# TensorE's steady work as pairs of 64-row products in a fused convolution and two-MLP kernel

### Which function is being tuned?

```python
def _attn_ref(x, weight):            # x (2, 4096, 192), weight (8, 7)
    w = softmax(weight)              # over the 7 taps
    x_pad = zeros(6 tokens) ahead of x
    out = np.einsum('hk,bskhg->bshg', w, windows_of_7(x_pad))

def _moe_ref(x, w_in, w_out):        # (8192,192) (192,2048) (2048,192)
    h = x @ w_in
    return np.maximum(0.01 * h, h) @ w_out

def _moe2_ref(x, w_in, w_out, a, b):
    h = x @ w_in
    P = a[0] + a[1] * h + a[2] * h**2 + a[3] * h**3
    Q = 1.0 + np.abs(b[0]) * np.abs(h) + np.abs(b[1]) * h**2
    return (P / (Q + 1e-06)) @ w_out
```

### Which lines change?

From step 2 to the end of the steady steps every product contracts 64 rows instead of 128. Two are issued side by side, one on the upper and one on the lower rows, into different PSUM banks: the two hidden tiles of a pair in an up projection, the two MLPs in a down projection. Each bank takes its other row half in a second pass, behind a semaphore of the first. The fifth term of an up projection is done for one row half alone; the operand for it on the other rows is a copy (`xs_again`) that ScalarE makes once per block and MLP. The convolution and the transposes are cut the same way. On VectorE the residue always follows its product in the same step; ScalarE takes the first power before the slope, and the reciprocal is parted in two. The steps at which the second input is split and the output leaves have moved by one, and GpSimd's denominator no longer waits for the previous residue. The buffer `fold` gives way to `xs_again`.

```diff
+ROWS_FROM = 2
+AHEAD, LATE = 2, (8, 10)
-CONV_AT, XT_AT, SPLIT_AT, FOLD_AT, OUT_AT = 7, 6, 7, 1, 2
+CONV_AT, XT_AT, SPLIT_AT, FOLD_AT, OUT_AT = 7, 6, 7, 2, 3
...
             def denominator(n):
                 pool.wait_ge(s_slope, n + 1)
-                if n < TAIL:
-                    wait(pool, s_res, n)
...
+            def x2_again(c):
+
+                act.wait_ge(s_x2_hi, c + 1)
+                nc.scalar.activation(xs_again[DR:P, :], xs[1][0:DR, 2, :].bitcast(F32), ACT.Copy).then_inc(s_x2_again, 1)
+
+            def xt_again(c):
+
+                act.wait_ge(s_xt_hi, 2 * c + 2)
+                nc.scalar.activation(xs_again[0:DR, :], xs[0][DR:P, 2, :].bitcast(F32), ACT.Copy).then_inc(s_xt_again, 1)
...
                 if n >= 0:
                     absolute(n)
+                if n > 0 and runs(conv_block(n), BLOCKS) and n != CONV_2:
+                    copy_conv(conv_block(n))
                 if phase == XT_AT and n > -LEAD and runs(m0 // STEPS, BLOCKS):
                     split_xt(m0 // STEPS)
+                if n >= 0:
+                    first_power(n)
+                if phase == XT_AT and n > -LEAD and runs(m0 // STEPS, BLOCKS):
+                    xt_again(m0 // STEPS)
                 if phase == OUT_AT and runs(o0, BLOCKS):
                     out_copies(o0)
-                if n >= 2 and phase != CONV_AT:
+                if n >= 0:
                     slope(n)
...
                 if n >= 0:
-                    reciprocal(n)
-                if phase == FOLD_AT and runs(o0, BLOCKS):
-                    out_leaves(o0)
+                    inverse_root(n)
+                if ends_block(n):
+                    split_x2((n + 2) // STEPS)
+                if n >= 0:
+                    square(n)
...
                     product(n)
-                    if phase != XT_AT - 1 or n == TAIL - 1:
-                        residue(n)
+                    residue(n)
...
+            def up_row_term(m, pair0, dst, rows, half, j):
+
+                here = half_rows(rows)
+                f = 2 * (pair0 % STEPS) + half
+                x_part = xs_again[here, :] if j == 4 and rows == m else xs[m][here, (0, 0, 1, 2, 2)[j], :]
+                return T.matmul(dst[:, half, :], wa[m][here, (0, 1, 0, 2, 3)[j], f * P:(f + 1) * P], x_part,
+                                start=(j == 0 and rows == half), stop=(j == 3 and rows != half))
+
+            def up_rows_first(m, pair0, dst, ready, done):
+
+                for j in range(5):
+                    ready(j)
+                    up_row_term(m, pair0, dst, 0, 0, j)
+                    last = up_row_term(m, pair0, dst, 1, 1, j)
+                last.then_inc(done, 1)
+
+            def up_rows_second(m, pair0, dst, first, count, done):
+
+                pe.wait_ge(first, count)
+                for j in range(4):
+                    up_row_term(m, pair0, dst, 1, 0, j)
+                    last = up_row_term(m, pair0, dst, 0, 1, j)
+                last.then_inc(done, 1)
...
+            def down_first(n, begin, end):
+
+                k2, k1 = n - LAG2, n + LEAD - LAG1
+                for j in range(begin, end):
...
+                    down_term(1, k2, 0, j, k2 % STEPS == 0)
+                    last = down_term(0, k1, 1, j, k1 % STEPS == 0)
+                    if j in (5, 9):
+                        last.then_inc(s_down_first, 1)
+
+            def down_second(n, begin, end):
+
+                k2, k1 = n - LAG2, n + LEAD - LAG1
+                for j in range(begin, end):
+                    if j in (0, 6):
+                        pe.wait_ge(s_down_first, 2 * (n - ROWS_FROM) + (1 if j == 0 else 2))
+                    last_2 = down_term(1, k2, 1, j, False)
+                    last_1 = down_term(0, k1, 0, j, False)
...
+                if by_rows:
+                    if n > ROWS_FROM:
+                        down_second(n - 1, *LATE)
+                    up_rows_second(1, n, hidden_2(n), s_h2_first, n - ROWS_FROM + 1, s_h2)
...
+                    for first in (True, False):
+                        if convolves:
+                            convolve_by_rows(conv_block(n), first)
+                        if transposes:
+                            transpose_x_by_rows(m0 // STEPS, first)
+                        if leaves:
+                            transpose_out_by_rows(o0, first)
+                        if transposes or leaves:
+                            down_first(n, 0 if first else AHEAD, AHEAD if first else 10)
+                    if convolves:
+                        down_first(n, 0, 10)
...
+                    up_rows_first(0, m0, hidden_1(n), lambda j: x1_ready(m0, j), s_h1_first)
+                    if special:
+                        down_second(n, 0, AHEAD)
+                    else:
+                        down_first(n, 0, AHEAD)
+                    up_rows_second(0, m0, hidden_1(n), s_h1_first, n - ROWS_FROM + 1, s_h1)
+                    if special:
+                        down_second(n, AHEAD, LATE[0])
+                    else:
+                        down_first(n, AHEAD, 10)
+                        down_second(n, 0, LATE[0])
```

More of the change, by code:

```diff
@@ L263, in conv_block, with ends_block @@
             return (n + LEAD + STEPS + XT_AT - CONV_AT) // STEPS if n % STEPS == CONV_AT else -1
+        def ends_block(n):
+            return n % STEPS == SPLIT_AT - 1 and 0 < (n + 2) // STEPS < BLOCKS - 1
         def staged(k):
@@ L568, in tail @@
                     split_x2(c)
-                    reciprocal(TAIL)
+                    inverse_root(TAIL)
+                    square(TAIL)
                     absolute(TAIL + 1)
@@ L767, in step @@
                 o0 = (n - STEPS - FOLD_AT) // STEPS
-                if phase == SPLIT_AT and runs((n + 1) // STEPS, BLOCKS):
-                    split_x2((n + 1) // STEPS)
-                if phase == XT_AT and n > -LEAD and runs(m0 // STEPS, BLOCKS):
+                if n == -1:
+                    split_x2(0)
+                if phase == XT_AT and -LEAD < n < 0:
                     split_xt(m0 // STEPS)
-                if phase == XT_AT and runs(n - 1, PAIRS):
-                    residue(n - 1)
                 if conv_block(n) == 1:
@@ L778, in step @@
                                            ALU.mult, ALU.max).then_inc(s_coef, 1)
-                if runs(n, PAIRS):
+                if n >= 0:
                     polynomial(n)
[L781 to L787, removed]
+                leaky_lo(m0)
+                for j in range(*split_with(m0)):
+                    split_lo(j)
+                if phase == FOLD_AT - 1 and runs((n + 1 - STEPS - FOLD_AT) // STEPS, BLOCKS):
+                    out_moves((n + 1 - STEPS - FOLD_AT) // STEPS)
+                if ends_block(n):
+                    split_x2((n + 2) // STEPS)
+                if n >= 0:
                     quotient_hi(n)
+                if phase == XT_AT - 1 and n > 0 and runs((m0 + 1) // STEPS, BLOCKS):
+                    split_xt((m0 + 1) // STEPS)
+                if n >= 0:
                     product(n)
-                    if phase != XT_AT - 1 or n == TAIL - 1:
-                        residue(n)
+                    residue(n)
             def tail(n):
@@ L888, in transpose_out, with convolve_by_rows @@
                 last.then_inc(s_ot, 1)
+            def convolve_by_rows(c, first):
+                if first:
+                    pe.wait_ge(s_x, 16 * (4 * c + 3))
+                else:
+                    pe.wait_ge(s_conv_first, c - FIRST_CONV_BY_ROWS + 1)
+                for h in range(HEADS):
+                    for rows in range(2):
+                        half = rows if first else 1 - rows
+                        here = slice(rows * DR, CROWS if rows else DR)
+                        g = half * HEADS + h
+                        last = T.matmul(conv_ps(c, half)[:, h], band[here, g, 0:CT], x_tok[here, :, g * G:(g + 1) * G],
+                                        start=first and h == 0, stop=not first, skip_group_check=True)
+                last.then_inc(s_conv_first if first else s_conv, 1)
@@ new lines, in transpose_x_by_rows @@
+            def transpose_x_by_rows(c, first):
+                if first:
+                    pe.wait_ge(s_conv_a, c + 1)
+                    pe.wait_ge(s_conv_b, c - 1)
+                else:
+                    pe.wait_ge(s_xt_first, c - FIRST_XT_BY_ROWS + 1)
+                for j, begin in enumerate(CFIRST):
+                    for rows in range(2):
+                        bank = rows if first else 1 - rows
+                        here = slice(rows * DR, CT if rows else DR)
+                        count = CT - DR if rows else DR
+                        start = COLS - CT - begin + rows * DR
+                        last = T.transpose(front_ps(c)[:, bank, start:start + count],
+                                           conv_sb[here, j, 0:P] if bank == 0 else conv_sb[here, j, D - P:D],
+                                           eye[here, here])
```

(38 more changed lines are left out.)

124 lines of the change are left out of this document (91 added, 33 removed).

### What does the profiler show before the change?

One profiled execution on the slowest core, in us unless ns is written; L12 is line 12 of the kernel. 1 busy time (PEld: TensorE's weight loads), 2 busy tenths in 40 slices (PEclk: granted clock), 3 DMA queues, 4 the chain that ended last, 5 costly groups with the idle time before them and its releaser, 6 DMA issues.

```text
span 1260.0 us, 15048 instructions
## 1 busy us (share of the span) xinstructions
PE 1240.5 (98%) x5856; PEld 1031.4 (82%) x5856; DVE 1039.0 (82%) x911; ACT 1042.8 (83%) x1026; POOL 612.7 (49%) x270
## 2 busy tenths in 40 slices
PE   8999999999999999999999999999999999999987
PEld 7888888888888888888888888888888888878866
DVE  6678888887887888878788888878878888787898
ACT  6788888888888888888888888888888888888886
POOL 0054554455455445444545544554554454455575
PEclk9999999999999999999999999999999999999989
DMA  9200000000000000000000000000000000000000
GB/s 212 64 14 1 21 7 1 26 1 27 1 1 27 1 26 2 1 26 1 27 1 18 10 1 26 1 27 1 1 27 1 27 1 1 14 1 14 1 1 25
DMA packets 24147, 21.37 MB, mean 17 GB/s; under 512 B 1715, under 2 KB 22797, under 8 KB 24077
## 3 DMA queue, kind: packets, MB, share of 16 engines
q1 hardware_dynamic: 23933, 20.32, 6.0%
q10 hardware_dynamic: 144, 0.10, 0.0%
HBM read 14.12 MB, written 6.29 MB: 16 GB/s over the span
## 4 chain that ended last, share of the span: by engine, by line
PE 94%; DVE 4%; ACT 1%; issue 1%; DMA 1%; SPq 0%; DVEq 0%
PE h L916 44%; PE acc L938 9%; PE acc L939 9%; PE acc L945 9%; PE acc L955 9%; PE acc L956 9%; PE h L858 2%; PE h L874 1%; DVE hi L730 1%; PE h L886 1%; PE acc L916 1%; PE h L885 1%; DMA pol<-in_moe_w_in 1%; DVE den L736 0%; DVE den L742 0%
## 5 line engine op out<-in xcount | busy, mean ns | idle before, releaser
L916 PE MATMUL h<-xs,wa 128*128 128x512 f32 x2520 | 602.2, 390 | 5.0 <-DVE pol L742 2.2
L410 POOL TENSOR_TENSOR den<-den,rec 128x1024 f32<-128x1024 f32 x123 | 297.1, 2416 | 626.2 <-DVE den L742 413.7
L916 PEld LDWEIGHTS h<-xs,wa 128*128 128x128 f32 x2520 | 471.3, 188 | 107.9 <-DVE pol L750 4.9
L415 POOL TENSOR_TENSOR lo<-den,rec 128x1024 fp32r<-128x1024 f32 x122 | 294.8, 2417 | 0.0
L730 DVE SCALAR_TENSOR_TENSOR hi<-pol,coef_a,rec 128x1024 fp32r<-128x1024 f32 x118 | 151.5, 1284 | 117.2 <-issue 75.4
L938 PE MATMUL acc<-hi,wb 128*128 128x512 f32 x496 | 197.3, 398 | 1.6 <-DVE hi L730 1.6
L955 PE MATMUL acc<-lo,wb 128*128 128x512 f32 x496 | 193.4, 390 | 0.7 <-POOL lo L415 0.7
L939 PE MATMUL acc<-hi,wb 128*128 128x512 f32 x496 | 193.3, 390 | 0.0
L956 PE MATMUL acc<-lo,wb 128*128 128x512 f32 x496 | 193.1, 389 | 0.0
L491 ACT ACTIVATE rec<-h 128x1024 f32<-128x1024 f32 x123 | 126.4, 1027 | 75.8 <-PE h L916 75.8
L756 DVE TENSOR_TENSOR lo<-h,hi 128x1024 fp32r<-128x1024 f32 x127 | 155.0, 1220 | 35.7 <-ACT hi L552 34.4
(11 more groups left out here) (136 smaller groups left out, 1017.8 us busy)
## 6 DMA issues: line engine op xcount, KB each, us to landing
out<-out_tok SPq DMA_DIRECT2D x15, 384.0 KB, 2.8
spare<-in_x SPq DMA_DIRECT2D x16, 247.5 KB
rec<-in_moe_w_out SPq DMA_DIRECT2D x4, 384.0 KB, 10.4
spare<-in_x SPq DMA_DIRECT2D x16, 82.5 KB
spare<-in_x SPq DMA_DIRECT2D x16, 78.0 KB
pol<-in_moe_w_out SPq DMA_DIRECT2D x3, 384.0 KB, 9.8
den<-in_moe_w_in SPq DMA_DIRECT2D x2, 512.0 KB, 10.5
rec<-in_moe_w_in SPq DMA_DIRECT2D x4, 256.0 KB, 9.9
```

The costliest lines, as they stand in the source:

```text
L410: nc.gpsimd.tensor_tensor(den_of(n)[:, :], den_of(n)[:, :], rec_of(n)[:, :], ALU.mult).then_inc(s_den, 1)
L415: nc.gpsimd.tensor_tensor(lo2[n % 2][:, :], den_of(n)[:, :], rec_of(n)[:, :], ALU.mult).then_inc(s_lo2, 1)
L916: return T.matmul(dst[:, half, :], lhs, xs[m][:, part, :], start=(j == 0), stop=(j == 4))
```

### What were the times without the change?

| what | value |
|---|---|
| median of 3 runs | 1261.08 us (1260.04 to 1263.06) |
| profiled execution, span | 1260.0 us |
| PE busy | 1240.5 us (98%), 5856 matmuls |
| DVE busy | 1039.0 us (82%) |
| ACT busy | 1042.8 us (83%) |
| POOL busy | 612.7 us (49%) |
| chain that ended last | PE 94%, DVE 4%, ACT 1% |

### Faster or slower?

Change in run time: +2.2%.

The kernel takes 1288.72 us (median of 4 runs, 1286.75 to 1290.32) against 1262.07 us before on the same chip: the ratio is 1.0216, with a 95% interval of 1.0196 to 1.0236. It is slower by about 27 us.

What follows compares the result with a forecast made beforehand. TensorE, busy all 200.00 us between 500 and 700 us, was taken to bound the kernel. Saving 0.45 us in 116 steps, 53 us, gave 1208 us; 10 us given back made 1218 us, range 1196 to 1268.

Steps and rivals of the forecast that it cites:

- TensorE bounds the kernel: Stretch from 500 to 700 us: TensorE busy all 200.00 us at clock 1.00, ScalarE 167.83, VectorE 165.54, GpSimd 100.25.
- A pair takes as long as one full product: TensorE's steps: two half products on disjoint rows and different banks take 0.2265 us, so 38 pairs take 8.61 us.
- The convolution was to keep its time: Convolution on TensorE: as many pairs as it had products, so still 1.64 us per block.
- halves in series: TensorE's half products: without any overlap the kernel would take near 2100 us; slower in any way had chance 0.17.
- The gain of 53 us: TensorE's steps: 0.45 us less in each of 116 of the 128 steps, all on the path.
- Around the convolution, split and output copies I expect waits of about 0.7 us per block: Steps with extra work: these waits and a little overhead per pair give back 10 us together.
- 1208: Whole kernel: the time in us after the 53 us saved, before anything is given back.
- The 10 us: Whole kernel: time given back by waits of about 0.7 us per block and a little overhead per pair.
- ScalarE at 90% of the shorter step: ScalarE's work per step rises from 7.6 to about 7.8 us with two new copies per block, against 8.61.
- the residue now stands ahead of the next polynomial: VectorE's order: noted beside denominator, reciprocal and quotient coming 1.25 us later; no time given for the residue.

Runs made afterwards that it cites:

- the third: The kernel after, with VectorE's residue of a pair moved behind the next pair's polynomial: 1234.22 us, ratio 0.9786.

### Why was the prediction wrong?

It forecast 1218 us (1196 to 1268), and the kernel takes 1288.72. The main cause is the new order on the other engines. In three steps of a block, work that waits for TensorE (two splits on VectorE, the first MLP's activation on ScalarE) stands ahead of the second MLP's quotient or product, these and the residue stand ahead of the next polynomial on VectorE, and TensorE waits for that polynomial. With only the residue moved behind the next polynomial, the changed kernel took 1234.2 us instead of 1288.7, and TensorE's waits for the polynomial fell from 44.5 to 1.2 us. The residue's place as such is not new: in the kernel before it stood ahead of the next polynomial too, in seven of eight steps. New are the eighth step and what now stands ahead of the quotient.

**TensorE bounds the kernel: right before, and no longer after.** Its busy time between 500 and 700 us went from 200.00 to 190.46 us.

**A pair takes as long as one full product: right.** 32 half products took 3.63 us, 0.227 us per pair, and an undisturbed step 8.61 us, as the sum had it. The Trainium skill's span model (TensorE: Matmul & The Clock Gate, section Measured speedup vs the span model) gives a group of packed tiles the time of one product and about 4 ns for each further tile. This case's trace agrees on the overlap, and shows no such surcharge in the distance of the pairs (0.227 us against 0.2265 for one full product). Two smaller terms were off. The convolution was to keep its time, and it took 2.15 us instead of 1.57. And halves in series would by the prediction's own rows come to about 2200 us (76 x 0.2265 = 17.2 us per step), not 2100; nothing else hangs on that.

**The gain of 53 us: of the right kind, but not all to be had.** With the same order on the other engines and the late residue, half rows took 1234.2 us and full rows 1271.4: 37 us. With the order of the change itself, half rows took 1288.7 and full rows 1295.4: 7 us. In the plain steps the whole gain is there (8.61 us instead of 9.06). A shorter TensorE step is worth only what the others let through.

**"Around the convolution, split and output copies I expect waits of about 0.7 us per block": this is the step that failed.** TensorE's waits for the polynomial and the split of x are 3.5 us per block, and all that these steps cost beyond plain ones grew by 5.3 us. Over the 14.5 blocks of the change (116 steps) that is 77 us where the sum had 10, and 1208 + 77 = 1285 us is nearly the 1288.7 measured. The 10 us had been taken from busy shares (ScalarE at 90% of the shorter step) and from the order in plain steps. No share shows what happens in the steps with extra work. At the second input's split the polynomial, TensorE's next up projection, the split, the quotient, the product, the residue and the next polynomial follow each other, in 12.6 us where TensorE's work by the rows before would take 10.3 (8.61 for the step, 1.64 for the convolution). At the output's transposes the path goes from TensorE's late up projection over ScalarE's activation and reciprocal to the quotient, 11.0 us instead of 9.0. The prediction saw that the denominator, reciprocal and quotient come later and that "the residue now stands ahead of the next polynomial", and gave neither a cost in time.

**The new order is a cost apart from the half rows.** On full rows it alone made the kernel 1295.4 us, 34 more than before, which is more than the change loses in all. One piece of it put into the kernel before, the residue in its own step at the one step of eight where it was put off, cost 9 us (1269.6). Another, the first power ahead of the slope, cost nothing (1260.0 us).

**But the half rows want that order.** With the old order and half rows the kernel took 1354.7 us, since the down products waited 46.4 us for the split of the second input. The likely reason is the pairing. Before, the second MLP's down projection and the first MLP's up projection, 2.3 us each, ran ahead of the down projection that needs the split. Side by side the two down projections start together, so the split is wanted about 4.5 us sooner, and it was put ahead of the quotient for that. The test: the split put behind the residue made the full-row kernel with the new order 25 us quicker (1295.4 to 1270.6) and the half-row one 19 us slower (1288.7 to 1307.6, with 28.4 us of waits of the down products for the split). The kernel that differs is the one with the pairing, though it differs in its row halves too; no run paired two full-row projections, so this is well supported and not proven.

**What of the loss is not explained singly.** The three long steps interact, and edits that lengthened one of TensorE's waits had more than their share: in the variants that took 1333 to 1429 us the granted clock was down as well. How much of the 34 us each piece of the order costs was not taken apart beyond the two pieces above and the split. Nor was the late residue tried in the kernel before itself, where TensorE was busy for all of the 200 us and had no such wait to lose.

### What carries over to other kernels?

When the bounding engine's step is made shorter, follow the order of each other engine through the steps with extra work, instruction by instruction, and not its busy share: an instruction that nothing urgent waits for (here the residue) must not stand ahead of one on the path (the polynomial). Joining two streams of work into pairs makes both wait for the later of their inputs, so ask first what each of them waited for before. And when a large change loses, run its order without its products and its products without its order; here that took two runs, and the third found a version at 0.9786 of the time before.

### What did the hardware show that was not expected?

VectorE and GpSimd get in each other's way. In the kernel with the late residue the quotient, which reads two SBUF tiles, takes 1926 ns on average between 300 and 700 us instead of 1284. A part of the timeline of that kernel:

```profile
602.40 2.40 POOL L430 TENSOR_TENSOR lo<-den,rec 128x1024 fp32r<-128x1024 f32 x1 [1.16 <-DVE den L780]
...
603.61 2.28 DVE L768 SCALAR_TENSOR_TENSOR hi<-pol,coef_a,rec 128x1024 fp32r<-128x1024 f32 x1
605.92 1.23 DVE L774 SCALAR_TENSOR_TENSOR den<-den,hi 128x1024 f32<-128x1024 f32 x1
```

GpSimd's product ends at 604.80 us and the quotient at 605.89, 1.09 us later: it runs almost wholly after it, though it is shown as started at 603.61. The polynomial and the first MLP's low part, which read one operand from PSUM, keep their 1281, 1216 and 1214 ns. GpSimd waits in the same way when VectorE was first: its denominator takes 2586 ns on average in the kernel after, 2416 before, and 2409 in the kernel after once it waits for the residue to end. This is the rule of the Trainium skill, SBUF — State Buffer, section Who interferes with whom: VectorE, with two SBUF inputs, and GpSimd share a pair of ports under an exclusive lock. The trace agrees with it. It did not decide the change itself (GpSimd's wait put back left the time at 1288.0 us), but it weighs in the variants. With the product put later too, the quotient took 2171 ns and the product 2140 between 300 and 700 us, and the kernel 1306.8 us instead of 1234.2; that the one made the other is likely and was not tested alone. With the residue late in four steps only, one residue (start 507.63 us) took 3.50 us beside GpSimd's denominator (507.65 to 510.04 us), and ended 1.09 us behind it.

TensorE's granted clock was lower in the kernels in which it waited longest. Its mean is 0.993 in the kernel after, 0.971 with the old order on half rows, 0.966 without the square, 0.965 with the residue late in four steps and 0.958 with the slope first. A mean of 0.966 over 1330 us is 90 us at half speed (1.2 GHz instead of 2.4), so up to 45 us of that run's time: part of why edits that should have moved the time by a few us moved it by 45 or more. How much of it lies on the path was not measured. One case in detail, with the residue late in four steps: TensorE was idle from 510.4 to 513.6 us, and the granted clock was 1.00 until 512, 0.79 in the next us, 0.50 from 513 to 519 and 1.00 again from 520. In the kernel after the clock was 1.00 up to 1150 us and 0.91 to 0.97 behind that, against 0.93 to 1.00 there before, so it has little part in the 27 us.
